# Rows of x scattered into per-expert regions during attention, in place of a sort and gathers after it

**Trace summary.** One profiled execution on the slowest core, in us unless ns is written; L12 is line 12 of the kernel. 1 busy time (PEld: TensorE's weight loads), 2 busy tenths in 40 slices (PEclk: granted clock), 3 DMA queues, 4 the chain that ended last, 5 costly groups with the idle time before them and its releaser, 6 DMA issues.

```text
span 896.0 us, 16946 instructions
## 1 busy us (share of the span) xinstructions
PE 853.4 (95%) x5312; PEld 773.8 (86%) x5312; DVE 394.5 (44%) x857; ACT 254.3 (28%) x527; POOL 410.3 (46%) x298
## 2 busy tenths in 40 slices
PE   4999999499999999999999999999999999999996
PEld 3988998389899899899998999999999998999995
DVE  7888897733333333333325554333232332233221
ACT  2334443021222122222213343233223232332221
POOL 9655664278874637445301223423522432423433
PEclk9999999599999999999999999999999999999998
DMA  5988995554534222235011000100110110000000
GB/s 146 249 240 249 256 257 148 190 157 125 205 104 157 97 89 90 97 127 194 24 55 54 13 24 1 47 25 0 45 28 1 44 26 0 35 0 0 36 1 36
DMA packets 47272, 82.23 MB, mean 92 GB/s; under 512 B 6688, under 2 KB 24992, under 8 KB 46832
## 3 DMA queue, kind: packets, MB, share of 16 engines
q1 hardware_dynamic: 38112, 63.73, 23.7%
q0 software_dynamic: 3520, 10.82, 4.1%
q10 hardware_dynamic: 5584, 6.92, 2.2%
HBM read 65.89 MB, written 15.55 MB: 91 GB/s over the span
## 4 chain that ended last, share of the span: by engine, by line
PE 77%; issue 11%; POOL 3%; DMA 3%; DVE 2%; SPq 2%; ACT 0%; POOLq 0%; DVEq 0%
PE bank L1249 10%; PE bank L1251 10%; PE bank L1250 10%; PE bank L1327 5%; PE bank L1328 5%; PE bank L1329 5%; PE bank L1346 5%; PE bank L1347 5%; PE bank L1348 5%; PE bank L1274 3%; DMA v_in<-vn 2%; POOL glo L589 2%; PE bank L1203 2%; PE bank L1179 2%; PE bank L1160 2%
## 5 line engine op out<-in xcount | busy, mean ns | idle before, releaser
L589 POOL TENSOR_TENSOR glo<-gf,ghi 128x512 fp32r<-128x512 f32 x96 | 124.0, 1292 | 302.9 <-ACT ghi L1092 302.9
L924 DVE TENSOR_SCALAR he<-he 128x512 f32<-128x512 f32 x96 | 41.0, 427 | 240.0 <-ACT he L1110 240.0
L1110 ACT ACTIVATE he<-bank 128x512 f32<-128x512 f32 x96 | 57.4, 598 | 252.6 <-PE bank L1329 252.6
L1346 PE MATMUL bank<-wout_hi,ghi 128*128 128x384 f32 x376 | 126.5, 336 | 0.3 <-issue 0.3
L1347 PE MATMUL bank<-wout_lo,ghi 128*128 128x384 f32 x376 | 126.2, 336 | 0.0
L1348 PE MATMUL bank<-wout_hi,glo 128*128 128x384 f32 x376 | 126.2, 336 | 0.0
L1327 PE MATMUL bank<-x2hi,win_hi 128*128 128x512 f32 x288 | 115.0, 399 | 0.0
L1328 PE MATMUL bank<-x2lo,win_hi 128*128 128x512 f32 x288 | 113.5, 394 | 0.0
L1329 PE MATMUL bank<-x2hi,win_lo 128*128 128x512 f32 x288 | 113.3, 393 | 0.0
L1249 PE MATMUL bank<-w_sb,hThi 128*128 x248 | 85.5, 345 | 1.2 <-issue 1.2
L1251 PE MATMUL bank<-w_sb,hTlo 128*128 x248 | 83.0, 335 | 0.0
(11 more groups left out here) (189 smaller groups left out, 1507.0 us busy)
## 6 DMA issues: line engine op xcount, KB each, us to landing
w_raw_up<-w SPq DMA_DIRECT2D x12, 768.0 KB, 5.5
w_raw_down<-w SPq DMA_DIRECT2D x12, 768.0 KB, 6.6
w_raw<-w SPq DMA_DIRECT2D x24, 256.0 KB, 4.5
y_rows<-ye ACTq DMA_DIRECT2D x31, 192.5 KB, 2.6
k_in<-kT SPq DMA_DIRECT2D x48, 96.0 KB, 3.3
r_in<-rT SPq DMA_DIRECT2D x48, 96.0 KB, 3.5
kn_in<-kn SPq DMA_DIRECT2D x24, 192.0 KB, 3.7
vT_in<-vT SPq DMA_DIRECT2D x48, 96.0 KB, 3.1
```

Source lines behind the costliest of these rows:

```text
L589: pool.tensor_tensor(glo[f % GS][:, :], gf[f % 2][:, :], ghi[f % GS][:, :].bitcast(F32), ALU.subtract).then_inc(s.g_lo, 1)
L1110: act.activation(he[f % 2][:, :], bank[1 + f % 2][:, :], ACT.Exp).then_inc(s.exp_done, 1)
L1346: pe.matmul(to, ghi[f % GS][:, rows], wout_hi[:, f, :], start=(f == 0), stop=False)
```

**Starting point.**

| | before |
|---|---|
| median of 3 runs | 899.83 us (896.53 to 900.78) |
| the profiled execution | 897.76 us |
| its span | 896.0 us |
| PE busy, share of the span | 853.4 us, 95% |
| DVE busy | 394.5 us, 44% |
| ACT busy | 254.3 us, 28% |
| POOL busy | 410.3 us, 46% |
| the chain that ended last, PE's share | 77% |

**Task.**

```python
for t in range(S):                       # B, H, S, D = 4, 8, 768, 48
    kt, vt, rt = (k[:, :, t], v[:, :, t], r[:, :, t])
    cur = np.einsum('bhd,bhe->bhde', u[None] * kt, vt)
    y[:, :, t] = np.einsum('bhd,bhde->bhe', rt, state + cur)
    state = w[None, :, :, None] * state + np.einsum('bhd,bhe->bhde', kt, vt)
...
logits = x @ w_gate                      # x: 3072 x 384, 8 experts
expert_idx = np.argmax(logits, axis=1)
probs = np.exp(logits - logits.max(-1, keepdims=True))
probs /= probs.sum(-1, keepdims=True) + 1e-09
gate_w = probs[np.arange(N), expert_idx]
for e in range(E):
    mask = expert_idx == e
    h = np.maximum(x[mask] @ w1[e], 0.0)         # 384 -> 1024
    out[mask] = gate_w[mask, None] * (h @ w2[e]) # 1024 -> 384
...
h = x @ w_in                                     # 384 -> 2048
g = np.where(h > 0.0, h, np.exp(np.minimum(h, 0.0)) - 1.0)
return g @ w_out                                 # 2048 -> 384
```

**Patch.** In attention, VectorE now chooses the expert of three chunks at a time, PE ranks their rows within each expert with small products whose counts carry on from group to group, and POOL scatters the three chunks' rows, one indirect transfer each and all three in a row, into a region of its own for each expert. A row carries two more numbers, its token and its gate, so the gate is applied to the result of the experts and no longer to x. After attention SP writes 128 rows of zeros behind each region, the counts give the first row of each tile, and ACT loads each tile with a plain transfer, two buffers deep. The global sort, the one-hot products and the 31 gathers are gone. TensorE runs 20 products on the identity after the last count. VectorE's and ScalarE's loops over the batches of attention are written out.

```diff
-XG = 8
+XG = 2
+HALF_B = NC // 2
 GS = 4
 Y_STEPS = (4, 6, 8, 10)
 DY = D + 1
+DX = D + 2
+REG = N + P
+WARM = 20
...
-        x_rows = nc.dram_tensor("x_rows", (N, D), F32, kind="Internal").ap()
+        x_sorted = nc.dram_tensor("x_sorted", ((E + 1) * REG, DX), F32, kind="Internal").ap()
...
-            def store(n, slot):
-                sp.wait_ge(s.xt_done, n + 1)
-                sp.dma_start(x_rows[bass.ds(n * P, P), :], xt[slot][:, :]).then_inc(s.x_out[slot], 16)
...
+            def fill(e, done):
+                row = sp.value_load(fill_row[0:1, e:e + 1], min_val=0, max_val=(E + 1) * REG - P)
+                sp.dma_start(x_sorted[bass.ds(row, P), :], zeros[:, :]).then_inc(done, 16)
...
             load_raw(2, True)
+            sp.wait_ge(s.fill_rows_ok, 1)
+            fill(0, s.fill_in)
+            for e in range(1, E):
+                fill(e, s.fills_in)
...
+            def scatter_x(b, c, group, slot, j):
+                pool.wait_ge(s.pos_done, group + 1)
+                pool.sem_inc(s.pool_turn, 1)
+                pool.wait_ge(s.gate_done, group + 1)
+                pool.sem_inc(s.pool_turn, 1)
+                pool.wait_ge(s.token_done, group + 1)
+                pool.sem_inc(s.pool_turn, 1)
+                pool.wait_ge(s.xt_done, NC * b + c + 1)
+                pool.sem_inc(s.pool_turn, 1)
+                pool.indirect_dma_start(x_sorted, bass.IndirectOffsetOnAxis(ap=pos_i[slot][:, j:j + 1], axis=0),
+                                        xt[:, c, :], None).then_inc(s.x_out[c], 16)
             def batch(b, fresh, last):
                 for c in range(NC):
                     n = NC * b + c
                     if not (last and c == NC - 1):
                         products(n + 1, (NC // 2) * b + (c + 1) // 2, (c + 1) % 2, fresh and c == 0)
                     first_experts(b, c)
+                    if c == 1 and not fresh:
+                        for j in range(HALF_B):
+                            scatter_x(b - 1, HALF_B + j, 2 * b - 1, 1, j)
+                    if c == 4:
+                        for j in range(HALF_B):
+                            scatter_x(b, j, 2 * b, 0, j)
...
-            pool.wait_ge(s.routed, 1)
-            for slot in range(2):
-                pool.wait_ge(s.x_out[slot], 16 * (NT // 2))
-            def gather(i):
-                if i >= XG:
-                    pool.wait_ge(s.xg_in[i % XG], 16 * (i // XG))
-                pool.indirect_dma_start(xg[:, i, :], None, x_rows,
-                                        bass.IndirectOffsetOnAxis(ap=ids_i[:, i:i + 1], axis=0)).then_inc(s.xg_in[i % XG], 16)
+            scatter_x(B - 1, 3, 2 * B - 1, 1, 0)
+            scatter_x(B - 1, 4, 2 * B - 1, 1, 1)
+            scatter_x(B - 1, 5, 2 * B, 2, 0)
...
-            for i in range(SLOT_TILES):
-                gather(i)
...
+            def choose(n, c0, g, group, par, last=False):
+                logs = lgt[:, c0:c0 + g, :]
                 dve.wait_ge(s.log_done, n + 1)
-                if not fresh:
-                    dve.wait_ge(s.exps_done, n - 1)
-                dve.sem_inc(s.dve_turn, 1)
-                dve.tensor_reduce(l_max[slot][:, :], lgt[:, bass.ds(n, 1), :].rearrange("p o e -> p (o e)"), AX.X, ALU.max, negate=True).then_inc(s.max_done, 1)
-            def row_gate(n, slot, fresh):
-                dve.wait_ge(s.exps_done, n + 1)
-                dve.sem_inc(s.dve_turn, 1)
-                if not fresh:
-                    dve.wait_ge(s.gate_done, n - 1)
-                dve.tensor_reduce(l_sum[slot][:, :], l_exp[slot][:, :], AX.X, ALU.add).then_inc(s.sum_done, 1)
-                dve.wait_ge(s.sum_done, n + 1)
-                if not fresh:
-                    dve.wait_ge(s.xt_done, n - 1)
-                dve.reciprocal(gate[slot][:, :], l_sum[slot][:, :]).then_inc(s.gate_done, 1)
+                dve.tensor_reduce(l_max[:, 0:g], logs, AX.X, ALU.max).then_inc(s.max_done, 1)
+                dve.wait_ge(s.max_done, group + 1)
+                dve.tensor_tensor(below_max[:, 0:g, :], logs, wide(l_max[:, 0:g], g), ALU.subtract).then_inc(s.below_max_done, 1)
+                dve.wait_ge(s.below_max_done, group + 1)
+                dve.scalar_tensor_tensor(cand[:, 0:g, :], below_max[:, 0:g, :], 0.0, rev_e[:, :].unsqueeze(1).to_broadcast([P, g, E]),
+                                         ALU.is_equal, ALU.mult).then_inc(s.cand_done, 1)
+                dve.wait_ge(s.cand_done, group + 1)
+                dve.tensor_reduce(best[:, 0:g], cand[:, 0:g, :], AX.X, ALU.max).then_inc(s.best_done, 1)
+                dve.wait_ge(s.best_done, group + 1)
+                dve.tensor_tensor(hot[par][:, 1:1 + g, :], cand[:, 0:g, :], wide(best[:, 0:g], g), ALU.is_equal).then_inc(s.hot_done, 1)
+                if not last:
+                    dve.wait_ge(s.hot_done, group + 1)
+                    with nc.allow_low_precision(reason="counts up to the number of chunks are exact"):
+                        dve.tensor_reduce(hot[1 - par][:, 0, :], hot[par][:, 0:1 + g, :].rearrange("p c e -> p e c"), AX.X, ALU.add)
+            def place(c0, g, group, par, used, first, to=None):
+                dve.wait_ge(s.ranks_done, group + 1)
+                dve.tensor_tensor(rank_e[:, 0:g, :], ps_r[:, 0:g, :], hot[par][:, 1:1 + g, :], ALU.mult).then_inc(s.rank_e_done, 1)
+                dve.wait_ge(s.rank_e_done, group + 1)
+                dve.tensor_reduce(rank[:, 0:g], rank_e[:, 0:g, :], AX.X, ALU.add).then_inc(s.rank_done, 1)
+                dve.wait_ge(s.rank_done, group + 1)
+                if not first:
+                    for c in range(c0, c0 + g):
+                        dve.wait_ge(s.x_out[c], used)
+                        dve.sem_inc(s.dve_turn, 1)
+                dve.scalar_tensor_tensor(pos_i[par if to is None else to][:, 0:g], best[:, 0:g], float(REG), rank[:, 0:g], ALU.mult, ALU.add).then_inc(s.pos_done, 1)
+                dve.wait_ge(s.exps_done, group + 1)
+                dve.tensor_reduce(l_sum[:, 0:g], l_exp[:, 0:g, :], AX.X, ALU.add).then_inc(s.sum_done, 1)
+                dve.wait_ge(s.sum_done, group + 1)
+                dve.reciprocal(xt[:, c0:c0 + g, D + 1], l_sum[:, 0:g]).then_inc(s.gate_done, 1)
...
+                    if c == 0 and not fresh:
+                        choose(n - 1, HALF_B, HALF_B, 2 * b - 1, 1)
+                    if c == HALF_B:
+                        choose(n - 1, 0, HALF_B, 2 * b, 0)
+                    if last and c == NC - 1:
+                        choose(n - 1, HALF_B, HALF_B - 1, 2 * b + 1, 1)
...
+                    if c == 0 and not fresh:
+                        place(HALF_B, HALF_B, 2 * b - 1, 1, 16 * b - 16, b == 1)
+                    if c == HALF_B:
+                        place(0, HALF_B, 2 * b, 0, 16 * b, fresh)
+                    if last and c == NC - 1:
+                        place(HALF_B, HALF_B - 1, 2 * b + 1, 1, 16 * b, False)
             scale(0, 0, 0, True)
-            batch(0, True, False)
-            with dve.Fori(1, B - 1) as b:
-                batch(b, False, False)
-            batch(B - 1, False, True)
+            for b in range(B):
...
+            logits(NT - 1, NC - 1)
+            choose(NT - 1, NC - 1, 1, 2 * B, 0, True)
+            place(NC - 1, 1, 2 * B, 0, 16 * (B - 1), False, 2)
...
+            dve.wait_ge(s.counted, 1)
+            rlink(dve.tensor_copy(n_e[:, :], bank[4][:, 0:E]))
+            dve.tensor_tensor(fill_row[:, :], n_e[:, :], first_row[:, :], ALU.add).then_inc(s.fill_rows_ok, 1)
...
-            rlink(dve.tensor_tensor(tile_hot[:, :, :], iota_i[:, :].unsqueeze(1).to_broadcast([P, NT, NI]),
-                                    q_f[:, :].unsqueeze(2).to_broadcast([P, NT, NI]), ALU.is_equal))
-            dve.tensor_tensor(tile_n[:, :, :], tile_hot[:, :, :], iota_j[:, :].unsqueeze(2).to_broadcast([P, NT, NI]), ALU.mult)
-            dve.tensor_scalar(tile_p[:, :, :], tile_hot[:, :, :], iota_p[:, 0:1], None, ALU.mult).then_inc(s.hot_done, 1)
-            for n in range(NT):
-                dve.tensor_scalar(row_hot[:, n, :], iota_r[:, :], r_f[:, n:n + 1], None, ALU.is_equal).then_inc(s.hot_done, 1)
-            dve.wait_ge(s.ids_psum, 1)
-            dve.tensor_copy(ids_i[:, :], bank[2][:, 0:NI]).then_inc(s.routed, 1)
-            rlink(dve.tensor_copy(ids_f[:, :], bank[2][:, 0:NI]))
...
+            rlink(dve.scalar_tensor_tensor(skipped[:, :], iota_s[:, :], float(E * REG), skipped[:, :], ALU.add, ALU.subtract))
+            dve.tensor_scalar(tile_row[:, :], skipped[:, :], float(REG), None, ALU.max).then_inc(s.rows_ok, 1)
...
+            def gate_and_id(i, slot, fresh):
+                if not fresh:
+                    dve.wait_ge(s.ye_done, i - 1)
+                dve.wait_ge(s.x_posed, i + 1)
+                dve.tensor_copy(gid[slot][:, :], xg[slot][:, D:DX]).then_inc(s.gid_done, 1)
             def v_out(i, slot, use, fresh):
                 if not fresh:
                     dve.wait_ge(s.ye_out[slot], 16 * use)
```

(174 more changed lines are left out.)

105 lines of the change are left out of this document (29 added, 76 removed).

**Estimate beforehand.** The prediction took the kernel, where the change acts, to be bound by a serial chain and not by an engine. It summed -6.5 - 0.5 + 2.5 - 1.5 = -6 us from 899.83, so 894 us, range 886 to 903 us.

**After the run.** Change in run time: +4.5%.

The changed kernel takes 938.72 us (median, 936.75 to 943.13) beside 898.95 us for the kernel before: 1.0447 times as long, 95% interval 1.0426 to 1.0468. That is 40 us slower, far outside the range of 886 to 903 us. The profiled execution has a span of 938.9 us.

The account below looks back on a forecast made before the run.

Parts of the forecast that it names:

- Routing: Between attention's last logits and the first tile of x on PE: 5 to 8 us shorter, say 6.5.
- A further 0.5 us from a clock kept up by 20 warming products: At the end of routing, PE idles some us behind its 20 warming products; a gain of 0.5 us counted.
- The small rankings on PE: In attention, where PE is busy throughout: eight small products at about 0.35 us each cost 2.5 us outright.
- VectorE's new work: In attention, about 2 us in a lump every third chunk, expected to fit VectorE's slack; nothing in the sum.
- the scatter issues inside attention: On GpSimd in attention: no term in the sum; only one issue behind the last logits priced, 1.2 us.
- The stores leaving SP's queue: In attention, stores no longer hold up loads: 1.5 us back of the 2.4 us PE idled in 50 to 88 us.
- The strongest counter-case named: In attention, three scatters in a row delay loads 1.5 us in each of eight groups, 12 us: 906 us; slower: 0.15.

**Why the prediction was wrong.**

The main cause of the 40 us: three scatter issues in a row keep GpSimd from its own products for 3.6 to 3.7 us, it then runs them back to back, and meanwhile VectorE's scaling of r, whose two inputs both lie in SBUF, is held (up to 6.12 us in place of 0.68; 1886 ns on average in place of 845). PE waits 24.6 us for the masked scores, which stand behind it in VectorE's list, and then runs its next products at the lower clock. Two runs that each break one link show it: with the same rows stored by ScalarE's queue, unsorted, and no issue on GpSimd in attention the kernel took 905.0 us, and with the scatters kept but the table of that scaling in PSUM it took 904.2 us, beside 938.7 for the change. With the scatters spread, one in each chunk, it took 911.6 us.

- Routing, forecast 5 to 8 us shorter: right. The last logits to the first tile of x on PE went from 18.8 to 12.2 us.
- A further 0.5 us from a clock kept up by 20 warming products: not seen. PE idled for 6.0 us behind them all the same, and the first expert products took 0.63 us each, as they had before.
- The small rankings on PE, forecast 2.5 us (eight at 0.35 us are 2.8): the size was off, since waiting wasn't in it. Their 31 products kept PE busy for 3.2 us, but PE also waited 5.8 us in total for VectorE's one-hot rows ahead of them, 9.7 us where ScalarE stored the rows and 13.5 us where the scatters were spread.
- VectorE's new work, forecast to fit its slack, and the scatter issues inside attention, whose time on GpSimd the sum put at nothing: this is the step that failed. I took VectorE's operations to last as long as in the profile of before, and gave the scatters a price on GpSimd only behind the last chunk. I never asked when GpSimd would run what the scatters displaced, and beside which of VectorE's operations. The runs showed 34 us in its place, the part of the time that went when either link was broken. The new work didn't fit by itself either: with the stores on ScalarE's queue attention still ended 16 us later than before, where the forecast left it 1 us (2.5 - 1.5).
- The stores leaving SP's queue, forecast 1.5 us back: the mechanism is there. PE waited 4.2 us for v_in before, 0.2 us in the change and 0.4 us where the table lay in PSUM. In the change it bought no time that shows, since PE waited 24.6 us for the masked scores.
- The strongest counter-case named, scatters in a row that hold up the loads by their bytes, 12 us: another cause, and the wrong size. The DMA share fell from 0.83 to 0.64 of attention. With the bursts kept on ScalarE's queue the time was 905.0 us.

Of the 49 us by which attention grew, 25.5 are waits of PE, 3.2 are the new small products and some 20 are products at the lower level of the clock: the 16 products of the scores of one chunk take 2.01 us at the lower level and 1.09 us at the full one. With the table in PSUM attention ends at about 169 us and not at 205, and the clock over it is 0.98.

What stays open: why even the best two runs are 5.5 and 6.3 us over the kernel before, in spite of 7 to 10 us less of routing. Their attention still ends some 13 us (table in PSUM) and 16 us (stores by ScalarE) later than before. Of these, PE is idle for 6.6 and 9.9 us more than before, and busy for 6.4 and 6.1 us more, of which 3.2 are the small products and the rest, some 3 us, comes at a granted clock of 0.98. PE waits there for the choosing (6.2 us with the table in PSUM, 9.7 us without issues), whose small operations are still held by GpSimd at times; the run with the table in PSUM has 4.5 us of waits for one more VectorE operation that the experiment itself put in. No run kept the choosing free of holds, so whether the new work would then fit isn't shown.

**What to carry to other kernels.**

An issue of an indirect transfer on GpSimd is not free because the engine has idle time: here 1.3 us each, three in a row, they cost 27 us more than when spread over three chunks. Before giving GpSimd more work, look in the timeline for which VectorE operations it will then run beside; those with two inputs in SBUF can be held. Moving one input to PSUM took the long holds of the scaling away, and so did plain stores on the queue of another engine. Choose a queue whose waits are already met, since its head holds every load behind it: with the same stores the kernel took 953 us on SP's queue and 905 on ScalarE's.

**What the runs showed of the hardware.**

- A VectorE operation with both inputs in SBUF that starts close to the start of a GpSimd operation can be held through several of them: 6.10 us across five in the change, the longest 6.12, and 2.23 us across two for a subtraction of 128x24 elements where the scatters were spread. It isn't always so. In the change the scaling of k (k_s), with both inputs in SBUF as well, was let through at 178 us after one operation though the next followed at once, and that one took 1.72 us in place of 1.27:

```profile
177.70 1.23 POOL L511 TENSOR_TENSOR kn_s<-kn_in,pw_kn 128x384 f32<-128x384 f32 x1 [0.18 <-DMA kn_in<-kn]
178.00 1.48 DVE L681 TENSOR_TENSOR k_s<-k_in,pw_k 128x512 f32<-128x512 f32 x1
178.89 1.72 POOL L517 TENSOR_TENSOR rk<-r_in,k_in 128x512 f32<-128x512 f32 x1
```

  What decides between the two isn't shown. Operations with one input in PSUM aren't held: the two that read the products' results (tiles own and xT) stayed at 0.68 to 0.69 us in every kernel, and the scaling of r went from 1886 to 678 ns on average when its table moved to PSUM. By the Trainium skill, SBUF — State Buffer, section "Who interferes with whom", a VectorE instruction with two SBUF inputs contends with a GpSimd instruction that reads SBUF, since its second input comes through a read port that both share, and one with at most one such input, outside VectorE's two-port modes, doesn't: the traces agree with both, 6.10 and 0.68 us. By the same page, section "Summary: rules for kernel authors", the one that issues second blocks until the first finishes. Here the block lasted through five instructions in one place and one in another, and the measurement decides.
- GpSimd's scatter issues by themselves didn't lengthen such an operation. With three issues added to the kernel before, the scaling of k ran wholly inside one of them and took its usual 0.68 us. It is GpSimd's products behind the issues that hold VectorE. When a hold sets in isn't settled: where the scatters were spread, a small subtraction began 0.38 us before an issue had ended and was held on through the two products behind it, 2.68 us in all.

```profile
67.88 1.29 POOL L552 DMA_INDIRECT scratch<-ident,lump_ids  x1 [0.30 <-issue]
...
68.26 0.68 DVE L685 TENSOR_TENSOR k_s<-k_in,pw_k 128x512 f32<-128x512 f32 x1
```

- The waits were paid nearly twice. 25.5 us of added waiting came with some 20 us of slower products behind them, at a granted clock of 0.88 over the stage. The Trainium skill, TensorE: Matmul & The Clock Gate, Part 1, says that the clock falls to 1.2 GHz when the engine has idled and returns to 2.4 GHz after sustained work; the rows, 2.01 us beside 1.09 for the same 16 products, agree.
